# Unit 0 inverted in one slot, its chain and its first MLP blocks placed a slot earlier, MLP weights scaled straight to f16

### What is the reference?

```python
k_n = k / (np.linalg.norm(k, axis=-1, keepdims=True) + 1e-06)
for t in range(S):                       # S = 768, B = 4, H = 8, D = 48
    kt, vt, bt = (k_n[:, :, t], v[:, :, t], beta[:, :, t, None])
    y[:, :, t] = np.einsum('bhd,bhde->bhe', q[:, :, t], state)
    v_old = np.einsum('bhde,bhd->bhe', state, kt)
    state = state + bt[:, :, :, None] * np.einsum('bhd,bhe->bhde', kt, vt - v_old)
...
xn = x / rms * rms_g                     # x: 3072 tokens x 384
g = xn @ w_gate
x = (g * (1.0 / (1.0 + np.exp(-g))) * (xn @ w_val)) @ w_out
...
h = x @ w_in
g = h * np.tanh(softplus(h))
out = g @ w_out
```

### What was edited?

The inversion of unit 0 now runs whole in slot -3, and slot -2 holds no second half. The chain, norm and xT of unit 0 move from slot -1 to slot -2 (its first step, KS, to the end of slot -3), and four of its MLP blocks (G0, V0, G1, V1) from slot 0 to slot -1. ScalarE scales and rounds a weight piece in one activation straight to f16, and VectorE forms the low part from the staged f32 weights with the same scale; the 27 pieces are spread as 11, 7, 5 and 4 over slots -3 to 0 instead of 9, 9 and 9, and each MLP block waits only for its own weights. For unit 0, VectorE makes the masked copy 1b and the matrix Tt, GpSimd's masks and kc_lo come at other steps, and ScalarE's copies of constants move. The extra matmuls end one slot's worth of steps earlier (unit 2 has none, unit 1 has them in its first half alone).

```diff
...
 PIECES = 6
+FIRST_MLP = ["G0", "V0", "G1", "V1"]
 MLP_STEPS = [f"{block}{n}" for block in MLP for n in range(PIECES)]
...
-    return [(step, Unit(v.c + ahead)) for ahead, step in STEP_ORDER if 0 <= v.c + ahead < units]
+    if v.c == -FIRST_AHEAD:
+        return [(step, Unit(0)) for step in INV]
+    return [(step, Unit(v.c + ahead)) for ahead, step in STEP_ORDER if 0 < v.c + ahead < units]
...
+    if v.c == -1:
+        return [(block, Unit(0)) for block in FIRST_MLP]
+    if v.c == 0:
+        return [(block, v) for block in MLP if block not in FIRST_MLP + ["O1", "O2"]]
     return [(block, v.back(1) if block in ("O1", "O2") else v) for block in MLP
...
 MASKED = 5
+FIRST_MASKS_AFTER = {"GA1": ["1a"], "GA3": ["2"], "P2": ["3"], "Z2": ["4"], "Z3": ["5"]}
 MASKS_AFTER = {"GA1": ["1a"], "GA3": ["1b", "2"], "P2": ["3"], "T2": ["4"], "P3": ["5"]}
...
            "keys": (4, PREP[2:], 0.265, 0.305), "query": (4, QUERY, 0.5, 0.94)}
+FIRST_SOONER = ("chain", "norm", "xT")
+FIRST_KS = 0.85
+FIRST_EXTRA = 0.22
+FIRST_AT = {"prep": (0.36, 0.4), "eps": (0.36, 0.4), "keys": (0.55, 0.6)}
+FIRST_MLP_AT = 0.06
 AHEAD = 4
...
+def masks_after(step, u):
+    return (MASKS_AFTER if u.c else FIRST_MASKS_AFTER).get(step, ())
...
             u = Unit(v.c + ahead)
+            if name in FIRST_SOONER and v.c < 0:
+                u = Unit(0 if v.c == -2 else -1)
             work = [(step, u) for step in steps] if 0 <= u.c < units else []
+            if name == "chain" and v.c == -2:
+                work = work[1:]
+            if name == "chain" and v.c == -3:
+                at.append((FIRST_KS, n, name, "KS", Unit(0)))
+        if v.c == -3:
+            start, end = FIRST_AT.get(name, (start, end))
+        if name == "mlp" and v.c == -1:
+            start = FIRST_MLP_AT
         shift = start - (lead if name == "inv" else 0.0)
         at += [(shift + (end - start) * (i + 0.5) / len(work), n, name, step, u) for i, (step, u) in enumerate(work)]
-    at += [((i + 0.5) / len(extra), len(STREAMS), name, step, None) for i, (name, step) in enumerate(extra)]
+    begin = FIRST_EXTRA if v.c == -3 else 0.0
+    at += [(begin + (1 - begin) * (i + 0.5) / len(extra), len(STREAMS), name, step, None) for i, (name, step) in enumerate(extra)]
     for _, _, name, step, u in sorted(at, key=lambda e: e[:2]):
...
-        INV_AT = tally(inversion_order, {"pe": lambda s: True, "act": in_act, "dve": lambda s: s == "KT" or not in_act(s)})
+        INV_AT = tally(inversion_order, {"pe": lambda s: True, "act": in_act})
+        IMM_STEP = {n: (c, step) for (kind, c, step), n in INV_AT.items() if kind == "pe"}
+        FIRST_DVE = {"GA0": ["KT"], "GA3": ["GA0"], "P1": ["GA1", "P1"], "P2": ["P2", "GA2"], "T2": ["GA3"]}
+        n_dve = 0
+        for n, (c, step) in sorted(IMM_STEP.items()):
+            if c == 0:
+                results = [(0, x) for x in FIRST_DVE.get(step, () if in_act(step) or step[0] == "G" else (step,))]
+            else:
+                results = [IMM_STEP[n - back] for back, kind in ((2, "GA"), (1, "KT")) if IMM_STEP[n - back][1][:2] == kind]
+                results += [] if in_act(step) or step[0] == "G" else [(c, step)]
+            for x in results:
+                n_dve += 1
+                INV_AT[("dve",) + x] = n_dve
         MASK_AT = {}
...
             for step, u in inversion_order(Unit(c), UNITS):
-                for mask in MASKS_AFTER.get(step, ()):
+                for mask in masks_after(step, u):
                     MASK_AT[u.c, mask] = len(MASK_AT) + 1
...
-        def w_bank(k):
-            return (psG, psV)[k % 2]
...
         W_STEPS = [("weights", (n, i)) for n in range(len(W_CHUNKS)) for i in range(W_SPLIT)]
-        SET_UP = {c: W_STEPS[(c + 3) * len(W_STEPS) // 3:(c + 4) * len(W_STEPS) // 3] for c in (-3, -2, -1)}
-        SET_UP[-3] = [("diagonal", level) for level in range(4, LEVELS + 1)] + SET_UP[-3]
+        EYES = [("diagonal", level) for level in range(4, LEVELS + 1)]
+        SET_UP = {-3: EYES[:1] + W_STEPS[:2] + EYES[1:2] + W_STEPS[2:4] + EYES[2:3] + W_STEPS[4:6] + EYES[3:] + W_STEPS[6:11],
+                  -2: W_STEPS[11:18], -1: W_STEPS[18:23], 0: W_STEPS[23:]}
         X_SPLIT = (6, 8, 10)
...
                 if n >= 2:
-                    sp.wait_ge(s_wup, W_SPLIT * (n - 1))
+                    sp.wait_ge(s_wlo, W_SPLIT * (n - 1))
                 if kind == "o":
...
                 elif level == 2:
+                    if u.c == 0:
+                        pool.wait_ge(s_nhi, gram(u, 3))
                     if u.back(2).exists():
...
                                             beta[:, u.par, :].unsqueeze(2).to_broadcast([P, H, D]), ALU.mult).then_inc(s_pkc, 1)
-                elif step == "P2":
+                elif step == ("P5" if u.c == 0 else "P2"):
                     pool.wait_ge(s_kchi, u.count(1, 1))
                     nc.gpsimd.tensor_tensor(kc_lo[:, u.tri, :, 0:D], kc[:, :, :], kc_hi[:, u.tri, :, 0:D], ALU.subtract).then_inc(s_kclo, 1)
-                for mask in MASKS_AFTER.get(step, ()):
+                for mask in masks_after(step, u):
                     masked(mask, u)
-                if step == "GA3":
+                if step == "GA3" and u.c:
                     pool.wait_ge(s_pm, pm(u, "1b"))
...
                 src = xbank(u, step)[:, :]
-                if step == "GA2":
+                if u.c == 0 and step == "GA0":
+                    for level in (2, 3):
+                        diagonal(level)
+                if step == ("GA0" if u.c == 0 else "GA2"):
                     if u.back(2).exists():
...
                     nc.scalar.copy(odd, columns(ident16, 1, 1).unsqueeze(1).to_broadcast(list(odd.shape))).then_inc(s_odd, 1)
-                if step == "P1":
+                if step == ("Z3" if u.c == 0 else "P1"):
                     act.wait_ge(s_pkc, u.count(1, 1))
...
                 scale = O_SCALE if kind == "o" else g_col[:, k:k + 1]
-                k = n * W_SPLIT + i
-                if k >= 2:
-                    act.wait_ge(s_wlo, k - 1)
-                up = w_bank(k)
-                nc.scalar.activation(up[:, :], stage[:, n % 2, cols], ACT.Copy, scale=scale).then_inc(s_wup, 1)
-                act.wait_ge(s_wup, k + 1)
-                nc.scalar.copy(hi[:, cols], up[:, :]).then_inc(s_whi, 1)
+                nc.scalar.activation(hi[:, cols], stage[:, n % 2, cols], ACT.Copy, scale=scale).then_inc(s_whi, 1)
...
+            def first_inv(step, u):
+                if step == "GA0":
+                    low_of(u, "KT")
+                if step == "P1":
+                    low_of(u, "GA1")
+                evict(step, u)
+                if step == "GA3":
+                    low_of(u, "GA0")
+                    dve.wait_ge(s_nhi, gram(u, 3))
+                    mask = const16[:, 1, :].unsqueeze(1).to_broadcast([P, HH, P])
+                    nc.vector.tensor_tensor(Noff[:, u.par, 1, HH:H, :], NA_hi[:, u.tri, HH:H, 0, :], mask, ALU.mult).then_inc(s_pm0, 1)
+                if step == "P1":
+                    dve.wait_ge(s_pm0, 1)
+                    dve.wait_ge(s_pm, pm(u, "1a"))
+                    nc.vector.tensor_tensor(Tt[:, u.par, :, :], Noff[:, u.par, 1, :, :],
+                                            ident16.unsqueeze(1).to_broadcast([P, H, P]), ALU.add).then_inc(s_tt1, 1)
+                if step == "P2":
+                    low_of(u, "GA2")
+                if step == "T2":
+                    low_of(u, "GA3")
             def inv(step, u):
+                if u.c == 0:
+                    first_inv(step, u)
+                    return
                 n = imm(u, step)
...
                         low_of(Unit(IMM_STEP[n - back][0]), IMM_STEP[n - back][1])
+                evict(step, u)
+            def evict(step, u):
                 if in_act(step):
...
                 hi, lo = weight_parts(kind, k)
-                nc.vector.tensor_tensor(lo[:, cols], w_bank(n * W_SPLIT + i)[:, :], hi[:, cols], ALU.subtract).then_inc(s_wlo, 1)
+                scale = O_SCALE if kind == "o" else g_col[:, k:k + 1]
+                nc.vector.scalar_tensor_tensor(lo[:, cols], stage[:, n % 2, cols], scale, hi[:, cols], ALU.mult, ALU.subtract).then_inc(s_wlo, 1)
...
                                     mm.then_inc(s_imm, 1)
-                    if u.c < 3:
+                    if u.c < 2:
                         for _ in range(KEEP_WARM):
...
                         pe.wait_ge(s_pm, pm(u, step[1:]))
-                    if level == 1:
+                    if level == 1 and u.c:
                         pe.wait_ge(s_pm, pm(u, "1b"))
+                    elif level == 1:
+                        pe.wait_ge(s_pm, pm(u, "1a"))
+                        pe.wait_ge(s_pm0, 1)
                     elif level == 2:
...
                 mm.then_inc(s_imm, 1)
-                if u.c < (3 if step in INV_FIRST else 2):
+                if u.c < (2 if step in INV_FIRST else 1):
...
                         else:
```

(9 more changed lines are left out.)

### What does the profiler show before the change?

One profiled execution on the slowest core, in us unless ns is written; L12 is line 12 of the kernel. 1 busy time (PEld: TensorE's weight loads), 2 busy tenths in 40 slices (PEclk: granted clock), 3 DMA queues, 4 the chain that ended last, 5 costly groups with the idle time before them and its releaser, 6 DMA issues.

```text
span 1121.7 us, 36415 instructions
## 1 busy us (share of the span) xinstructions
PE 1072.1 (96%) x15964; PEld 832.7 (74%) x15964; DVE 536.6 (48%) x1021; ACT 645.2 (58%) x1244; POOL 450.0 (40%) x315
## 2 busy tenths in 40 slices
PE   3667999999999999999999999999999999999998
PEld 1347999999999999999999999964444444444443
DVE  6666666666666666666666653453122212222111
ACT  6886777777777777777777765463332323333322
POOL 5666766666666666666666660000000000000000
PEclk9889999999999999999999999999999999999999
DMA  4330111111111111111111000340000001010000
GB/s 139 106 115 24 31 31 31 31 31 31 32 31 31 31 31 32 31 32 31 31 31 31 17 17 10 136 143 27 29 29 29 29 19 38 1 57 1 29 1 29
DMA packets 40332, 44.47 MB, mean 40 GB/s; under 512 B 6000, under 2 KB 34288, under 8 KB 39792
## 3 DMA queue, kind: packets, MB, share of 16 engines
q1 hardware_dynamic: 40176, 42.15, 12.5%
HBM read 32.70 MB, written 9.44 MB: 38 GB/s over the span
## 4 chain that ended last, share of the span: by engine, by line
PE 91%; DVE 3%; ACT 3%; issue 2%; POOL 1%; DMA 0%; SPq 0%; ACTq 0%; DVEq 0%
PE bank L1261 26%; PE bank L1314 17%; PE bank L1299 17%; PE bank L1272 13%; PE bank L1143 3%; PE bank L1169 3%; PE bank L1185 3%; PE bank L1183 2%; PE bank L1225 1%; PE bank L1202 1%; PE bank L1221 1%; PE bank L1232 1%; POOL Noff L645 1%; PE bank L1123 1%; PE bank L1212 1%
## 5 line engine op out<-in xcount | busy, mean ns | idle before, releaser
L645 POOL TENSOR_TENSOR Noff<-NA_hi,const 128x512 f16<-128x512 f16 (+1 forms) x144 | 258.2, 1810 | 120.7 <-ACT NA_hi L701 115.0
L870 ACT ACTIVATE g_hi<-bank 128x512 f16<-128x512 f32 x96 | 57.3, 597 | 235.1 <-PE bank L1299 235.1
L1077 DVE TENSOR_TENSOR g_lo<-gg,g_hi 128x512 f16<-128x512 f32 x96 | 66.4, 691 | 258.7 <-ACT gg L873 258.6
L1261 PE MATMUL bank<-xT_hi,wg_hi 128*128 128x128 f16 x864 | 158.5, 220 | 2.9 <-DVE wo_lo L1032 2.9
L1261 PE MATMUL bank<-xT_hi,wv_hi 128*128 128x128 f16 x864 | 156.3, 219 | 2.2 <-DVE hid_lo L1024 2.2
L1261 PE MATMUL bank<-xT_lo,wg_hi 128*128 128x128 f16 x864 | 158.3, 220 | 0.0
L1261 PE MATMUL bank<-xT_hi,wg_lo 128*128 128x128 f16 x864 | 158.3, 219 | 0.0
L1272 PE MATMUL bank<-hid_hi,wo_hi 128*128 128x128 f16 x864 | 156.3, 219 | 1.2 <-DVE hid_lo L1024 1.2
L1261 PE MATMUL bank<-xT_lo,wv_hi 128*128 128x128 f16 x864 | 156.3, 219 | 0.0
L1261 PE MATMUL bank<-xT_hi,wv_lo 128*128 128x128 f16 x864 | 156.2, 219 | 0.0
L1272 PE MATMUL bank<-hid_lo,wo_hi 128*128 128x128 f16 x864 | 156.1, 219 | 0.0
(11 more groups left out here) (151 smaller groups left out, 2927.3 us busy)
## 6 DMA issues: line engine op xcount, KB each, us to landing
stage<-w_out SPq DMA_DIRECT2D x7, 768.0 KB, 4.7
k_raw<-k_tok SPq DMA_DIRECT2D x24, 192.0 KB, 2.3
q_raw<-q_col SPq DMA_DIRECT2D x48, 96.0 KB, 2.9
v_raw<-v_tok SPq DMA_DIRECT2D x24, 192.0 KB, 2.9
x_col<-x2T SPq DMA_DIRECT2D x24, 192.0 KB, 2.1
xt<-x_col SPq DMA_DIRECT2D x6, 768.0 KB, 4.4
out_col<-ot SPq DMA_DIRECT2D x6, 768.0 KB, 3.5
stage<-w_in SPq DMA_DIRECT2D x3, 1024.0 KB, 5.1
```

The lines of the kernel that those rows point to most:

```text
L645: nc.gpsimd.tensor_tensor(Noff[:, u.par, level % 2, hs, :], NA_hi[:, u.tri, hs, 0, :], mask, ALU.mult).then_inc(s_pm, 1)
L870: nc.scalar.activation(g_hi[:, x.f % 4, :], HB[x.f % 4][:, :], ACT.Mish, scale=1.0 / W_SCALE).then_inc(s_ghi, 1)
L1077: nc.vector.tensor_tensor(g_lo[:, x.f % 4, :], gg[:, x.f % 2, :], g_hi[:, x.f % 4, :], ALU.subtract).then_inc(s_glo, 1)
L1261: mm = nc.tensor.matmul(out[:, m * P:(m + 1) * P], w[:, k, f * P:(f + 1) * P], x[:, u.par, k, :], start=(k == 0 and i == 0), stop=(k == KT ...
```

### How long did it take before?

| quantity | before |
|---|---|
| median of 3 runs (lowest to highest) | 1123.55 us (1123.08 to 1125.4) |
| the profiled execution's own time | 1123.47 us |
| its span in the trace | 1121.7 us |
| TensorE busy, share of the span | 1072.1 us, 96% |
| ScalarE busy | 645.2 us, 58% |
| VectorE busy | 536.6 us, 48% |
| GpSimd busy | 450.0 us, 40% |

### What was predicted before the run?

TensorE bounds the kernel from slot 0 on; before that, ScalarE and the inversion's serial steps. 15 - 5.5 - 5.5 - 6 - 2 = -4 us gives about 1119.5 us, range 1113 to 1126.

### Did it help?

Run time went up by 0.91%.

| quantity | before | after |
|---|---|---|
| median | 1124.26 us (1123.08 to 1125.4) | 1134.19 us (1132.7 to 1134.42) |
| ratio after to before, 95% interval | | 1.0091 [1.0079, 1.0103] |
| the profiled execution's own time | 1123.47 us | 1134.42 us |
| its span | 1121.7 us | 1132.5 us |
| ScalarE busy | 645.2 us | 631.0 us |

The changed kernel is slower by 0.9%, about 10 us; 1119.5 us was predicted.

A forecast was written before the change was run, and what follows sets the result against it.

The forecast's parts named there:

- the three slots behind it: Slots -2, -1 and 0, after unit 0's longer first slot: to give back 19 us in all.
- The first slot: Slot -3: second half of unit 0's inversion added, four levels of 4.4 us less about 2.5 us, 15 us more.
- Slots -2 and -1: Second and third slots, limited by ScalarE and serial inversion steps: ScalarE relieved, 23 us expected each, 5.5 less.
- The four MLP blocks: Moved from slot 0 into TensorE's idle time in slot -1: 144 matmuls take 8 us, slot 0 loses 6.
- The shorter wait for the weights: Each MLP block waits only for its own weights: 2 us less at the first.
- The rival that the prediction named: Later three slots, held by inversion-step latency, give back only 12 of 15 us: 1126.5 us; slower overall had chance 0.18.

### Why was the prediction wrong?

The main cause: the inversion of unit 0 in one slot makes that slot 14.4 us longer, and the three slots behind it, which were to pay for it with 19 us, gave back 3.4 us. In the changed kernel each of them is held at 27 to 28 us mostly by GpSimd's chain of operations, which the change leaves in place for every unit but the first. With that reordering alone the kernel took 1137.6 us, 14.2 us more than before. That GpSimd holds these slots is shown from both sides: with six more masks in them, 12.7 us at 2.1 us each, the kernel took 10 us longer (1144.24 against 1134.19 us), with some 21 us of mask work taken away it took 8.3 us less (1125.9 us).

This table has the four slots, in us, from one unit's Gram matmuls to the next unit's, each row from one trace and rounded (the chain of waits puts the kernel before at 85.6 us for the last three):

| kernel | slot -3 | slot -2 | slot -1 | slot 0 | the last three |
|---|---|---|---|---|---|
| before | 25.8 | 27.0 | 31.7 | 26.8 | 85.5 |
| changed | 40.2 | 27.3 | 28.1 | 26.8 | 82.2 |
| changed, four MLP blocks back in slot 0 | 39.9 | 27.3 | 25.3 | 28.8 | 81.4 |
| changed, reordering alone (blocks, weight form, spread and waits put back) | 41.0 | 26.8 | 29.3 | 28.4 | 84.4 |
| changed, masks of units 1 to 3 cut | 40.9 | 23.7 | 24.6 | 24.6 | 72.9 |
| before, new weight form alone | 27.7 | 26.3 | 30.0 | 27.0 | 83.2 |
| before, masks cut alone | 25.8 | 26.6 | 31.7 | 28.4 | 86.6 |
| before, new weight form and masks cut | 27.7 | 24.1 | 26.3 | 28.3 | 78.6 |

Step by step:

- The first slot was to grow by 15 us, four levels of 4.4 us less 2.5 us for what leaves GpSimd. It grew from 25.8 to 40.2 us, 14.4 us. The path was right, and the size came out partly by luck. The third level's first step (P3) came 13.0 us behind the Gram matmuls instead of 17.7, 4.7 us sooner and not 2.5; from it to unit 1's Gram matmuls it took 27.2 us instead of 8.2, 19.0 us more and not 17.6. This is P3 in the changed kernel's timeline of TensorE; in the kernel before it started at 28.21 us:

```profile
23.39 0.64 PE L1235 MATMUL bank<-Tm,Noff 128*128 128x64 f16 x8
```

- Slots -2 and -1 were to fall from 28.5 us to 23 us, because ScalarE, busy 9.8 us of 10 between 80 and 90 us, was taken for the limit of both together with the serial steps. This is the step that failed. 28.5 us was the mean of three unlike slots, and the window lies in the longest. Slot -2 did not move (27.0 and 27.3 us, where GpSimd's chain goes on as before), and slot -1 went from 31.7 to 28.1 us. ScalarE was relieved (4.9 and 6.9 us of 10 in two windows of the changed kernel), but its relief alone is worth little: with the new weight form alone, 27 passes of about 0.59 us fewer, the kernel before took 1123.05 us against 1123.42 us on the same chip. GpSimd's masks cut alone gave 1123.75 us, both together 1117.46 us. The two limits lay on top of each other. The busy share showed both: in the window that the prediction read for ScalarE, GpSimd is busy 10.00 us of 10, and it was passed over.
- The four MLP blocks were to fit into TensorE's idle time in slot -1, and slot 0 was to lose 6 us when their 144 matmuls leave it. This failed too. With the blocks put back in slot 0 the changed kernel took 1133.99 us, as long as with them moved, but slot -1 lasted 25.3 us instead of 28.1, and slot 0 28.8 us instead of 26.8. So they cost 2.8 us where they were to cost nothing and freed 2.0 us where 6 were counted.
- The shorter wait for the weights was to give 2 us. Before, TensorE waited 2.9 us for the last weight piece (the line below); the changed kernel's trace has no such wait. The wait lies at the end of slot -1, the only one of the three that shrank. What its removal alone is worth was not separated. With the MLP blocks left in slot 0, the weights' new form, spread and shorter waits together took 3.6 us off (1137.6 to 1133.99 us), most of it in slot -1 (29.3 to 25.3 us).

```profile
PE bank L1261 <- DVE wo_lo L1032: 2.9, 1, 2.9
```

- The rival that the prediction named, that the slots are held by the latency of the inversion's steps and give back 12 of 15 us (1126.5 us), pointed the right way and was still too mild. Those steps are part of the loop, and GpSimd's masks are the other part: with the masks cut the changed kernel's three slots last 72.9 us instead of 82.2.

GpSimd is not the whole of it. With its masks cut, the changed kernel's three slots are still 12.6 us shorter than before and not 19, and the kernel at 1125.9 us is still not faster than the one before. With the same cut and the same weight form in both, the old order took 1117.46 us and the new one 1125.9 us. What the next limit consists of was not separated.

How the loop could be read from the trace of the kernel before, without an experiment: GpSimd's timeline there has mask 1a of the units 1 to 4 at 41.61, 68.68, 99.26 and 126.64 us, periods of 27.1, 30.6 and 27.4 us, and one unbroken stretch in the first of them. These are the lines of GpSimd between the second mask and the end of kc:

```profile
48.16 3.24 POOL L645 TENSOR_TENSOR Noff<-NA_hi,const 128x512 f16<-128x512 f16 x2 [5.39 <-ACT NA_hi L701]
51.35 2.13 POOL L663 TENSOR_TENSOR Tt<-Noff,const 128x1024 f16<-128x1024 f16 x1
53.44 0.92 POOL L656 TENSOR_TENSOR kc_lo<-kc,kc_hi 128x384 f16<-128x384 f32 x1
54.31 6.30 POOL L645 TENSOR_TENSOR Noff<-NA_hi,const 128x1024 f16<-128x1024 f16 x3
60.56 1.17 POOL L626 TENSOR_TENSOR kq_lo<-q_raw,kq_hi 128x512 f16<-128x512 f32 x1
61.67 0.84 POOL L652 TENSOR_TENSOR kc<-kn,beta 128x384 f32<-128x384 f32 x1
```

That is 14.3 us without a gap from the second mask to kc, and with the way back (the Gram matmuls that wait for kq_lo, two evictions each, the normalisation, mask 1a) it makes the slot's 27 us. The chain of waits of the kernel before names GpSimd in this slot as well:

```profile
48.16 3.24 POOL Noff L645 x2
51.40 2.08 POOL Tt L663
...
54.31 2.14 POOL Noff L645
```

GpSimd is idle in a third of the slot and can still be its limit, because its idle time is the other half of the same loop.

Other explanations. The extra matmuls: with these put back the changed kernel took 1133.5 us, 0.7 us less, within the scatter. TensorE's clock itself stays open in part: from 50 to 122 us the granted clock was 0.88 before the change, 0.76 after it and 0.80 with the extra matmuls back, so no run shows what the old clock would give. Against it as the main cause speaks that with the four MLP blocks back in slot 0 it was 0.65 in that stretch and the time the same. The new weight form: alone it costs the kernel before nothing in sum, but it makes the first slot 1.9 us longer (27.7 against 25.8 us), which the shorter slots behind it give back. There the chain of waits runs through its low parts, which take up to 2.6 us each; that this comes from meeting GpSimd (below) is likely and not shown.

### What carries over to other kernels?

Before paying for shorter stages, follow each engine's in-order chain from one round of the loop to the next and compare the periods; an engine that is 60% busy can set the round if its next batch waits for the end of its last one by way of other engines. Where two such loops have about the same length, relieving either can measure as zero, and only both together show the gain. A mean over several rounds hides which of them a limit holds: here the slots of 27.0, 31.7 and 26.8 us went into the forecast as 28.5 each. Unit 0's inversion in one slot cost 14 us, of which the slots behind it returned 3.4 while GpSimd's masks stayed where they were.

### What did the runs show of the hardware that was not expected?

The low part of a weight piece is one VectorE operation in both forms. From PSUM and SBUF it took 674 to 692 ns in slot -3 of the kernel before. From two SBUF operands its spread is wide (changed kernel, the first nine pieces; ns min/median/max):

```profile
L1095 DVE SCALAR_TENSOR_TENSOR wg_lo<-stage,g_col,wg_hi x9: 734/1122/1941, 20.4 to 44.2; 128x512 f16<-128x512 f32 x9
```

The long ones overlap GpSimd's masks, and GpSimd's operations grow beside them. At 63.52 us a piece takes 1.25 us while Tt on GpSimd takes 2.57 us against 2.13 before (timelines of VectorE and GpSimd, changed kernel):

```profile
63.52 1.25 DVE L1095 SCALAR_TENSOR_TENSOR wv_lo<-stage,g_col,wv_hi 128x512 f16<-128x512 f32 x1
```

```profile
64.17 2.57 POOL L702 TENSOR_TENSOR Tt<-Noff,const 128x1024 f16<-128x1024 f16 x1
```

The Trainium skill, in SBUF — State Buffer, section Who interferes with whom, says that a VectorE instruction with two SBUF inputs contends with a GpSimd instruction that reads SBUF, because its second input comes through a read interface which both share. The trace agrees: the four pieces between 47.6 and 60.9 us meet no mask of GpSimd and take 0.74 to 0.75 us, and beside the masks a piece takes up to 1.94 us.
